# Transposing q, k and f on VectorE instead of TensorE in a fused attention and MLP kernel

## The chip, the cores and the metric

One Trainium2 chip, one of its cores. The metric is device time of one execution in microseconds (us). The core has TensorE (PE) for matmuls and transposes into PSUM, VectorE (DVE), ScalarE (ACT), GpSimd (POOL) and SyncE (SP); SP issues nearly all loads here. Each engine works through its own list of instructions in order and waits at semaphores.

## The reference, cut to what matters

Batch 4, 8 heads, 768 tokens, head width 48. A gated linear attention is followed by two mixing MLPs over 384 channels.

```python
f = 1.0 / (1.0 + np.exp(-f_logit))
for t in range(S):
    state = f[:, :, t, :, None] * state + np.einsum('bhd,bhe->bhde', k[:, :, t], v[:, :, t])
    y[:, :, t] = np.einsum('bhd,bhde->bhe', q[:, :, t], state)
...
h = xt @ U @ V                      # first MLP, x = y of all heads
u = x + h.transpose(0, 2, 1)
x = u + np.maximum(u @ w_ch1, 0.0) @ w_ch2
...
theta = x @ w_theta                 # second MLP
y = w_tok_r @ (x * cos(theta)) + w_tok_i @ (x * sin(theta))
u = x + y
out = u + np.maximum(u @ w_ch, 0.0)
```

## The kernel before, in words

The attention runs in chunks of 128 tokens (six per batch, C = 6), with two heads side by side in 128 partitions (four pairs, NP = 4), so it needs q, k and the gates with the head width on partitions and the tokens along the free axis. They are loaded with tokens on partitions (`load`, L380, one DMA of 1,024 rows of 192 bytes each) and transposed on TensorE against an identity matrix into two PSUM banks, `ring_r`.

A chunk c goes through these steps, each of which is a group of instructions on several engines:

- f: four transposes of the gate logits (L1040), then ScalarE takes exp(-f) into `decay` (L605).
- G: VectorE adds 1 (L771) and makes the running product by four scans (L777).
- L and K: ScalarE takes the logarithm (L611) and the exponential of its negative (L614) into `keep`. Each change between Ln and Exp is a table load.
- N: VectorE refines `keep` by one Newton step (L784, L787).
- qk: four transposes each of q and k (L1049), which VectorE multiplies by `keep` and `decay` on the way out (L792, L796).
- A: four transposes of the scaled keys (L1059), which ScalarE copies to `kback` (L618), and 16 score matmuls (L1066), masked by VectorE (L803).
- y: outputs from state and scores (L1084, L1090), the state's increment (L1099), and the state update on VectorE (L816, L821).

Batch 0 goes through these steps alone (list `ALONE`). After that a loop runs three times: in it TensorE does the first MLP of batch b ("up" steps of nine matmuls, "dn" steps of twelve, at L1022 to L1024) with the attention of batch b + 1 between. Where each attention step stands among the ups and dns is written out once by `spread`, which gives each step in the list `ATTENTION` some room (`ROOM`) counted in TensorE's time; all engines follow this one order. The steps h, v and t ("lead" and "tail") lead from the attention's output to the MLP's input. Each up leaves `ring_m` (three banks) through ScalarE (hh, L640) and VectorE (hl, L854); each third dn through VectorE (L860), from where ScalarE stores it. A last iteration without attention and then the second MLP, again a loop over batches, follow.

SP loads f and then q, k, v of each chunk in this order, each as soon as the transposes two chunks earlier have freed its slot; v waits for the state's increment of an earlier chunk. In the first stage SP also loads the gate logits of batches 1 to 3 once more (`gate_raw`) for a test of how far the gates decay, and the weights.

Of the kernel before, what the change touches and what calls it, by code (L numbers as in the profile page):

```python
# [14 lines left out]
P = 128  # L15
# [31 lines left out]
ATTENTION = [("f", 0), ("G", 0), ("f", 1), ("G", 1), ("L", 0), ("K", 0), ("N", 0)]  # L47
ALONE = [("f", 0), ("G", 0), ("L", 0), ("f", 1), ("G", 1), ("K", 0), ("N", 0)]
for _c in range(C):
    _f = [("f", _c + 2), ("G", _c + 2)] * (_c + 2 < C)  # L50
    _l, _k, _n = ([(_kind, _c + 1)] * (_c + 1 < C) for _kind in ("L", "K", "N"))
    _y = [("y", _c - 1)] * (_c > 0)
    if _c == 0:
        ATTENTION += [("qk", _c)] + _l + _k + [("A", _c)] + _f + _n
# [5 lines left out]
ATTENTION_KINDS = ("f", "G", "L", "K", "N", "qk", "A", "y")  # L60
# [35 lines left out]
ROOM = {"f": 2, "G": 3, "L": 3, "K": 4, "N": 2, "qk": 4, "A": 4, "y": 4, ("K", 1): 6}  # L96
# [21 lines left out]
def iteration(more):  # L118

    if not more:  # L120
# [5 lines left out]
    for s in spread(UP0[first:] + DN[0] + UP1, ATTENTION, PE_NS, ROOM):  # L126
# [16 lines left out]
R_INDEX = {s: n for n, s in enumerate([(fill, s[1]) for s in ATTENTION for fill in R_FILLS.get(s[0], [])]  # L143
                                      + LEAD + TAIL)}
NR = len(R_INDEX)

LEAD_HI = {s: n for n, s in enumerate(s for s in R_INDEX if s[0] == "t" or s == ("h", 1))}
# [3 lines left out]
assert NM % MB == 0 and NR % 2 == 0  # L151


def r_done(a, fill, c=None):

    if c is None:
        return NR * a + R_INDEX[fill] + 1
    return NR * a - NR * (c < 0) + R_INDEX[(fill, c % C)] + 1

AHEAD = 3

# [33 lines left out]
def program(nc, q, k, v, f_logit, U, V, w_ch1, w_ch2, w_theta, w_tok_r, w_tok_i, w_ch, out):  # L201
# [4 lines left out]
    with ctx:  # L206
# [22 lines left out]
        with one:  # L229
# [9 lines left out]
            q_in = sb("q_in", [P, NXS, H, 64], FP32, one)  # L239
            k_in = sb("k_in", [P, NXS, H, 64], FP32, one)  # L240
            f_in = sb("f_in", [P, NXS, H, 64], FP32, one)
# [3 lines left out]
            excess = sb("excess", [P, NP, P], FP32, one)  # L245
# [6 lines left out]
            x_tile = sb("x_tile", [P, C, DM], FP32, one)  # L252
            u_tile = sb("u_tile", [P, C, DM], FP32, one)
            uw = sb("uw", [P, C, R], FP32, one)
            h_part = sb("h_part", [P, HALF], FP32, one)
            add_parts = sb("add_parts", [P, 2, 3, R], FP32, one)

            vw = sb("vw", [R3, S], F32R, one)
            h1 = sb("h1", [R3, DM], F32R, one)
            with ExitStack() as raw:  # L260
                vw_raw = sb("vw_raw", [R3, S], FP32, raw)
            x2_out = sb("x2_out", [P, NXS, DM], FP32, one)
# [56 lines left out]

        def pairs(t):  # L320
# [8 lines left out]
        s_qk = [sem(f"qk_loaded{n}") for n in range(NXS)]  # L329
        s_v = [sem(f"v_loaded{n}") for n in range(3)]  # L330
# [15 lines left out]
        s_x2 = [sem(f"x2_stored{n}") for n in range(NXS)]  # L346
# [32 lines left out]
        def _(sp):  # L379
            def load(a, c, src, dst, loaded):  # L380
                rows = slice(c * P, (c + 1) * P)
                sp.dma_start(dst[:, c % 2, :, 0:D],
                             src[bass.ds(a, 1), :, rows, :].rearrange("a h s d -> s (a h) d")
                             ).then_inc(loaded[c % 2], 16)

            def load_f(a, c):
                if not (isinstance(a, int) and a == 0 and c < 2):
                    sp.wait_ge(pe_r, r_done(a, "f", c - 2))
                load(a, c, f_logit, f_in, s_f)

            def load_qkv(a, c):
                if not (isinstance(a, int) and a == 0 and c < 2):
                    sp.wait_ge(pe_r, r_done(a, "k", c - 2))
                load(a, c, q, q_in, s_qk)
                load(a, c, k, k_in, s_qk)
                if c == 2 and not isinstance(a, int):
                    sp.wait_ge(pe_y, C * a)
                elif c >= 3 or not isinstance(a, int):

                    sp.wait_ge(pe_s, NST * a + (c - 2 if c >= 3 else c - 1))  # L400
                sp.dma_start(v_in[:, c % 3, :, :],
                             v[bass.ds(a, 1), :, c * P:(c + 1) * P, :].rearrange("a h s d -> s (a h) d")
                             ).then_inc(s_v[c % 3], 16)
# [6 lines left out]
            for n in range(NXS):  # L410
                sp.sem_inc(s_x2[n], 16)
                sp.sem_inc(s_out[n], 16)

            load_f(0, 0)
            for c in range(C - 1):
                load_f(0, c + 1)
                load_qkv(0, c)
            load_gate(1)
            load_qkv(0, C - 1)
# [37 lines left out]
            sp.wait_ge(dve_r, NR * B)  # L457
# [4 lines left out]
            def load_x2(b, k):  # L462
                rows = slice(k * P, (k + 1) * P)
                if not isinstance(b, int):
# [4 lines left out]
            def load_xr(b, k):  # L469
                rows = slice(k * P, (k + 1) * P)  # L470
                if not isinstance(b, int):
# [6 lines left out]
            for n in range(NXS):  # L478
                sp.wait_ge(s_x2[n], 16 * (1 + C // 2))
            for kk in range(C):  # L480
                load_x2(0, kk)

            sp.wait_ge(dve_m, NM * B + M_FREE)
            for n in range(NXS):
                sp.wait_ge(s_x2[n], 16 * (1 + B * C // 2))
# [9 lines left out]
            with sp.Fori(0, B - 1) as b:  # L495
# [12 lines left out]
        def _(pool):  # L508
# [42 lines left out]
            first(0)  # L551
            for n in range(3):
# [6 lines left out]
            with pool.Fori(1, B) as b:  # L559
# [31 lines left out]
            with pool.Fori(0, B - 1) as b:  # L591
# [5 lines left out]
        def _(act):  # L597
            def attention(a, step):
                kind, c = step
                if kind == "f":  # L600
                    act.wait_ge(pe_r, r_done(a, "f", c))
                    if c >= 2 or not isinstance(a, int):

                        act.wait_ge(dve_r, r_done(a, "k", c - 2))
                    act.activation(decay[:, c % 2, :, :], pairs(ring_r[R_INDEX[step] % 2]), ACT.Exp, scale=-1.0  # L605
                                   ).then_inc(act_e, 1)
                elif kind == "L":
                    act.wait_ge(dve_g, C * a + c + 1)
                    if c >= 3 or not isinstance(a, int):
# [9 lines left out]
                elif kind == "y":  # L619
                    act.wait_ge(pe_y, C * a + c + 1)  # L620
                    if not isinstance(a, int):
# [4 lines left out]
            def lead(a, step):  # L626
                n, i = R_INDEX[step], step[1]
                if step == ("h", 1):
                    act.wait_ge(pe_r, NR * a + n + 1)
                    act.activation(h1[:, :], ring_r[n % 2][0:R3, 0:DM], ACT.Copy).then_inc(act_lead, 1)  # L630
                elif step[0] == "t":
                    act.wait_ge(pe_r, NR * a + n + 1)
# [3 lines left out]
            def mix_mlp(b, step):  # L636
# [4 lines left out]
                elif step[0] == "dn" and step[3] == 2:  # L641
# [3 lines left out]
                                  .rearrange("a s d -> s a d"), x2_out[:, tile % 2:tile % 2 + 1, :]  # L645
                                  ).then_inc(s_x2[tile % 2], 16)
# [67 lines left out]
            with act.Fori(0, B - 1) as b:  # L714
                for ahead, step in iteration(True):
                    if step[0] in ATTENTION_KINDS:
                        attention(b + 1, step)
                    elif step in R_INDEX:
# [3 lines left out]
            for _, step in iteration(False):  # L722
                if step in FRONT_UNDER:
                    second_act(0, step, 0)
                elif step in R_INDEX:
# [9 lines left out]
            with act.Fori(0, B - 1) as b:  # L735
# [600 lines left out]
```

## Time and profile before

| | |
|---|---|
| median of 3 runs | 759.37 us (759.17 to 760.91) |
| the profiled execution | 759.84 us, of which its span is 758.2 us |
| mean granted TensorE clock | 0.982 of 2.4 GHz |
| PE busy | 718.4 us (95%), 5634 matmuls |
| DVE busy | 398.2 us (53%) |
| ACT busy | 285.9 us (38%) |
| POOL busy | 120.8 us (16%) |
| loads on SP's queue | 117872 packets, 47.59 MB, 28.1% of 16 engines' span |

The profile is one execution. Matmuls are pipelined: a matmul's duration overlaps the next one's, so the time that a group takes of TensorE's list is read from the chain of waits, where the pieces lie end to end. The first 80 us are batch 0's attention and the weights; the loop's three iterations go from 80 to 421 us; the second MLP starts near 517.

### The profile page before, as it was taken

To read this page: it belongs to the slowest core of one execution; us is meant where nothing else is said; L and a number is where in the kernel's file an instruction comes from. 1 tells how busy PE (TensorE), PEld (TensorE's weight loads), DVE (VectorE), ACT (ScalarE), POOL (GpSimd) and SP (SyncE) were. 2 spreads that over 40 slices of the span, in tenths; PEclk is the share of its full clock that TensorE was granted. 3 is DMA by queue.
4 is the path that set the end of the run, shared out by engine and by line. 5 is a ranking of instruction groups with operands and counts; after the bars stand their busy time and mean duration, and the time that the engine had idled before them with its cause. 6 is when DMAs were issued, how large, how long until landed. Compare 5 with 4: busy or idle time off the path is not lost.

```text
span 758.2 us, 14792 instructions
## 1 busy us (share of the span) xinstructions
PE 718.4 (95%) x5634; PEld 684.7 (90%) x5634; DVE 398.2 (53%) x782; ACT 285.9 (38%) x464; POOL 120.8 (16%) x114
## 2 busy tenths in 40 slices
PE   3775899999999999999999999997999999999998
PEld 2663899999999999999999999997999999999998
DVE  4887475672375672375672412465465355446314
ACT  5672364541364541264541212354332332233311
POOL 1006700000000000000000000016442442442330
PEclk9997799999999999999999999998999999999999
DMA  9599325230125240135200180013104004102101
GB/s 135 112 202 309 47 45 105 54 74 11 35 45 102 53 74 11 34 49 99 42 2 15 50 321 22 11 43 105 31 8 150 21 10 133 43 10 88 38 1 62
DMA packets 121384, 53.12 MB, mean 70 GB/s; under 512 B 102417, under 2 KB 119313, under 8 KB 121329
## 3 DMA queue, kind: packets, MB, share of 16 engines
q1 hardware_dynamic: 117872, 47.59, 28.1%
q10 hardware_dynamic: 3456, 4.72, 1.9%
q8 instruction: 44, 0.72, 0.4%
q14 instruction: 12, 0.09, 0.0%
HBM read 42.86 MB, written 9.44 MB: 69 GB/s over the span
## 4 chain that ended last, share of the span: by engine, by line
PE 87%; DVE 6%; ACT 2%; DMA 2%; issue 2%; SPq 1%; DVEq 0%; ACTq 0%
PE bank L1022 23%; PE bank L1024 22%; PE bank L1023 22%; PE bank L1066 3%; PE bank L1090 3%; PE bank L1049 2%; PE bank L1200 2%; PE bank L1084 2%; DMA gate_raw<-in_f_logit_dram 2%; PE bank L1059 1%; PE bank L1132 1%; PE bank L1099 1%; PE bank L1040 1%; DVE decay L777 1%; PE bank L1179 1%
## 5 line engine op out<-in xcount | busy, mean ns | idle before, releaser
L570 POOL TENSOR_TENSOR zf<-xa,sincos 128x384 f32<-128x384 f32 x48 | 49.2, 1047 | 525.2 <-PE bank L1024 416.0
L1022 PE MATMUL bank<-uth,w1h 128*128 128x384 f32 x288 | 101.4, 352 | 2.9 <-DVE x_out L860 1.7
L1022 PE MATMUL bank<-w2h,hh 128*128 128x384 f32 x288 | 101.4, 352 | 0.0
L1022 PE MATMUL bank<-zh,wth 128*128 128x384 f32 x288 | 99.9, 347 | 0.0
L1024 PE MATMUL bank<-uth,w1l 128*128 128x384 f32 x288 | 97.1, 337 | 0.0
L1024 PE MATMUL bank<-zh,wtl 128*128 128x384 f32 x288 | 97.0, 337 | 0.0
L1023 PE MATMUL bank<-utl,w1h 128*128 128x384 f32 x288 | 97.0, 337 | 0.0
L1023 PE MATMUL bank<-zl,wth 128*128 128x384 f32 x288 | 96.9, 337 | 0.0
L1024 PE MATMUL bank<-w2h,hl 128*128 128x384 f32 x288 | 96.6, 336 | 0.0
L1023 PE MATMUL bank<-w2l,hh 128*128 128x384 f32 x288 | 96.5, 335 | 0.0
L640 ACT ACTIVATE hh<-bank 128x384 fp32r<-128x384 f32 x96 | 46.8, 488 | 128.2 <-PE bank L1024 128.2
L854 DVE SCALAR_TENSOR_TENSOR hl<-bank,hh 128x384 fp32r<-128x384 f32 x96 | 53.0, 555 | 79.2 <-ACT hh L640 79.2
L1022 PEld LDWEIGHTS bank<-uth,w1h 128*128 128x128 f32 x288 | 54.6, 190 | 5.5 <-issue 2.4
L1022 PEld LDWEIGHTS bank<-w2h,hh 128*128 128x128 f32 x288 | 54.1, 188 | 2.5 <-issue 0.9
L1023 PEld LDWEIGHTS bank<-utl,w1h 128*128 128x128 f32 x288 | 54.8, 190 | 0.0
L1022 PEld LDWEIGHTS bank<-zh,wth 128*128 128x128 f32 x288 | 54.7, 190 | 0.0
L1023 PEld LDWEIGHTS bank<-zl,wth 128*128 128x128 f32 x288 | 54.7, 190 | 0.0
L1024 PEld LDWEIGHTS bank<-zh,wtl 128*128 128x128 f32 x288 | 54.5, 189 | 0.0
L1024 PEld LDWEIGHTS bank<-uth,w1l 128*128 128x128 f32 x288 | 54.5, 189 | 0.0
L1023 PEld LDWEIGHTS bank<-w2l,hh 128*128 128x128 f32 x288 | 54.2, 188 | 0.0
L1024 PEld LDWEIGHTS bank<-w2h,hl 128*128 128x128 f32 x288 | 54.1, 188 | 0.0
L580 POOL TENSOR_TENSOR zl<-zf,zh 128x768 fp32r<-128x768 f32 x24 | 44.1, 1840 | 23.2 <-ACT zh L674 21.1
(130 smaller groups left out, 1285.1 us busy)
## 6 DMA issues: line engine op xcount, KB each, us to landing
f_in<-in_f_logit_dram SPq DMA_DIRECT2D x24, 192.0 KB, 4.2
q_in<-in_q_dram SPq DMA_DIRECT2D x24, 192.0 KB, 3.2
k_in<-in_k_dram SPq DMA_DIRECT2D x24, 192.0 KB, 3.9
v_in<-in_v_dram SPq DMA_DIRECT2D x24, 192.0 KB, 4.0
w_raw<-in_moe_w_ch_dram SPq DMA_DIRECT2D x6, 768.0 KB, 16.6
x_spill<-x_out ACTq DMA_DIRECT2D x24, 192.0 KB, 2.0
xa<-x_spill SPq DMA_DIRECT2D x24, 192.0 KB, 3.0
xr<-x_spill SPq DMA_DIRECT2D x24, 192.0 KB, 3.0
```

The costliest lines, as they stand in the source:

```text
L570: ins = pool.tensor_tensor(zf[:, k % 2, i, :], xa[:, k % C, :], sincos[k % 2][:, i, :], ALU.mult)
L580: pool.tensor_tensor(zl[:, k % C, :, :], zf[:, k % 2, :, :], zh[:, k % C, :, :].bitcast(FP32), ALU.subtract).then_inc(pool_zl, 1)
L640: act.activation(hh[:, step[2], :], ring_m[n % MB][:, 0:TT], ACT.Relu).then_inc(act_hi, 1)
L854: dve.scalar_tensor_tensor(hl[:, f, :], got[:, 0:TT], 0.0, hh[:, f, :].bitcast(FP32), ALU.max, ALU.subtract).then_inc(dve_m, 1)
L1022: pe.matmul(out_ap, wh, xh, start=start, stop=False)
L1023: pe.matmul(out_ap, wh, xl, start=False, stop=False)
L1024: return pe.matmul(out_ap, wl, xh, start=False, stop=stop)
L1049: ins = pe.transpose(to[:, p * P:(p + 1) * P], src[:, slot, 2 * p:2 * p + 2, :].rearrange("p h d -> p (h d)"), ident[:, :])
L1066: ins = pe.matmul(to[j][:, p * P:(p + 1) * P], kd[rows, slot, p, :], qd[rows, slot, p, :], start=True, stop=True)
L1084: pe.matmul(bank_y[toks, 2 * D * p:2 * D * (p + 1)], qd[:, slot, p, toks], state[:, p, :], start=True, stop=False)
L1090: ins = pe.matmul(bank_y[toks, D * h:D * (h + 1)], scores[:, j, p, toks], v_in[:, c % 3, h, :], start=(c == 0), stop=(c == 0 or j == 1))
L1200: ins = pe.transpose(to[:, kk * P:(kk + 1) * P], src[:, kk * P:(kk + 1) * P], ident[:, :])
```

## The change

For batches 1 to 3, q, k and f are loaded in blocks of 32 tokens by 32 (or 16) of the head width, so that one VectorE instruction that transposes each 32x32 block of a 128x512 tile gives the layout needed. Two chunks (a pair) are loaded together: 16 DMAs for each of f, q and k, of 32 partitions each. The step f becomes a VectorE transpose into `decay`, on which ScalarE then works in place; a new step T, after N, transposes q and k into `qd` and `kd`; qk multiplies them in place. Batch 0 stays on TensorE. The blocks' unused columns are set once by GpSimd.

With it: the loops over batches are unrolled; the first eight steps of batches 2 and 3 (f0, G0, f1, G1, L0, K0, N0, T0) are placed among the last dn steps of the iteration before (`BEGIN`); `ROOM` and the order within a chunk change; A does its scores before the keys' transposes, in batch 0 too; N uses `kd` as its scratch in place of `excess`; the first MLP's output is written over `u_tile`; SP's order of loads changes, the first pair of batch 1 standing right behind the weights.

```diff
-        ATTENTION += [("qk", _c)] + _y + _l + [("A", _c)] + _f + _k + _n
+        ATTENTION += [("qk", _c)] + _l + _y + [("A", _c)] + _f + _k + _n + _t
+BEGIN = 8
-ROOM = {"f": 2, "G": 3, "L": 3, "K": 4, "N": 2, "qk": 4, "A": 4, "y": 4, ("K", 1): 6}
+ROOM = {"f": 3, "G": 5, "L": 3, "K": 4, "N": 4, "T": 4, "qk": 6, "A": 5, "y": 0, ("y", C - 1): 6, ("A", 0): 16, ("T", 5): 7}
...
     for n, s in enumerate(DN[1]):
         out.append((0, s))
         out += [(1, x) for x in LEAD_AT[n]]
+        if b < B - 2 and 1 <= n <= BEGIN:
+            out.append((2, ATTENTION[n - 1]))
...
+            def load_blocks(a, c, src, dst, loaded):
+                half = pair(a, c) % 2
+                for i in range(4):
+                    wide = 32 if i % 2 == 0 else D - 32
+                    for p in range(NP):
+                        rows = src[a, 2 * p + i // 2, c * P:(c + 2) * P, 32 * (i % 2):32 * (i % 2) + wide]
+                        sp.dma_start(dst[32 * i:32 * i + 32, p, 8 * half:8 * half + 8, 0:wide],
+                                     rows.rearrange("(j r) d -> r j d", r=32)).then_inc(loaded[half], 16)
+            def load_pair(a, c):
+                n = pair(a, c)
+                if n < 2:
+                    sp.wait_ge(pe_r, r_done(0, "f", C - 1))
+                else:
+                    sp.wait_ge(dve_ft, 2 * (n - 1))
+                load_blocks(a, c, f_logit, f_blk, s_fb)
+                if n < 2:
+                    sp.wait_ge(pe_r, r_done(0, "k", C - 1))
+                else:
+                    sp.wait_ge(dve_kt, 2 * (n - 1))
+                load_blocks(a, c, q, q_blk, s_qkb)
+                load_blocks(a, c, k, k_blk, s_qkb)
...
+            ahead = [(a, c) for a in range(1, B) for c in range(0, C, 2)]
+            load_pair(*ahead[0])
             sp.wait_ge(dve_flag, 1)
...
-            with sp.Fori(0, B - 1) as b:
-                for c in range(C):
-                    load_f(b + 1, c)
-                    load_qkv(b + 1, c)
+            for n, (a, c) in enumerate(ahead):
+                if n + 1 < len(ahead):
+                    load_pair(*ahead[n + 1])
+                load_v(a, c)
+                load_v(a, c + 1)
...
+            for n, (blk, value) in enumerate(((f_blk, 60.0), (q_blk, 0.0), (k_blk, 0.0))):
+                for i in (1, 3):
+                    pool.memset(blk[32 * i:32 * i + 32, :, :, D - 32:32], value).then_inc(pool_pads, 1)
...
+                if kind == "f" and later(a):
+                    if c == 0 and a == 1:
+                        dve.wait_ge(pool_pads, 2)
+                    dve.wait_ge(s_fb[pair(a, c) % 2], 16 * 16 * (pair(a, c) // 2 + 1))
+                    dve.transpose(decay[:, c % 2, :, :], block_chunk(f_blk, a, c)).then_inc(dve_ft, 1)
...
+                elif kind == "T":
+                    dve.wait_ge(dve_k, C * a + c + 1)
+                    dve.wait_ge(s_qkb[pair(a, c) % 2], 2 * 16 * 16 * (pair(a, c) // 2 + 1))
+                    dve.wait_ge(pe_y, C * a + c - 1)
+                    dve.transpose(qd[:, c % 2, :, :], block_chunk(q_blk, a, c))
+                    dve.transpose(kd[:, c % 2, :, :], block_chunk(k_blk, a, c)).then_inc(dve_kt, 1)
+                elif kind == "qk" and later(a):
+                    n = C * (a - 1) + c + 1
+                    dve.wait_ge(dve_kt, n)
+                    dve.tensor_tensor(qd[:, c % 2, :, :], qd[:, c % 2, :, :], keep[:, c % 3, :, :], ALU.mult)
+                    dve.tensor_tensor(kd[:, c % 2, :, :], kd[:, c % 2, :, :], decay[:, c % 2, :, :], ALU.mult
+                                      ).then_inc(dve_qk, 1)
...
-            with pe.Fori(0, B - 1) as b:
-                for ahead, step in iteration(True):
+            for b in range(B - 1):
+                for ahead, step in iteration(b):
```

The new order of a middle chunk of batches 2 and 3, ups and dns among it: A1, dn, f3, G3, dn, K2, N2, dn, T2, qk2, dn, L3, y1, A2; and later A3, up, f5, up, G5, up, K4, N4, up, T4, up, qk4, up, L5, y3, A4. The opening of batch 1: f0, up, G0, up, f1, G1, up, L0, K0, up, N0, T0, up, qk0, up, L1, K1, up, A0. There, before, L0 stood ahead of the third up.

## Rows read from the trace of the kernel before

**Rows 1.** Windows: stretch and its length, busy us of each engine, granted clock, DMA.
```profile
194.70:308.10 113.40, 112.15 (x1025) 106.22 (x1024) 62.21 (x128) 45.81 (x72) 0.00 (x0) 1.00 0.28 53
205.20:286.00 80.80, 80.45 (x822) 75.67 (x821) 51.92 (x108) 40.57 (x62) 0.00 (x0) 1.00 0.37 67
286.00:308.10 22.10, 22.10 (x148) 21.17 (x147) 5.18 (x10) 2.39 (x5) 0.00 (x0) 1.00 0.06 19
```
**Rows 2.** Groups by line and shape on TensorE, 194.7 to 308.1: busy us, mean ns.
```profile
L1049 PE MATMUL bank<-ident,k_in 128*128 128x128 f32 x24 | 3.7, 278 | 0.0
L1049 PE MATMUL bank<-ident,q_in 128*128 128x128 f32 x24 | 3.6, 272 | 0.0
L1040 PE MATMUL bank<-ident,f_in 128*128 128x128 f32 x24 | 3.6, 272 | 0.0
```
**Rows 3.** The chain of waits, second iteration: start, us, what.
```profile
205.37 0.44 PE bank L1040 x4
...
218.45 0.65 PE bank L1059 x4
...
225.03 0.87 PE bank L1049 x8
...
258.20 0.37 PE bank L1022
...
259.97 0.44 PE bank L1040 x4
...
263.53 0.89 PE bank L1049 x8
...
271.51 0.44 PE bank L1059 x4
```
**Rows 4.** Waits of TensorE at 194-198, 308-312 and in the opening at 218.
```profile
PE bank L1022 <- DVE x_out L860: 0.9, 1, 0.9
...
PE bank L1022 <- DVE x_out L860: 0.8, 1, 0.8
...
PE bank L1059 <- DVE kd L796: 0.4, 1, 0.4
```
**Rows 5.** Groups by line and shape on VectorE, whole span.
```profile
L899 DVE TENSOR_SCALAR turn<-turn 128x384 f32<-128x384 f32 x24 | 18.8, 785 | 0.8
...
L792 DVE TENSOR_TENSOR qd<-bank,keep 128x512 f32<-128x512 f32 x24 | 16.5, 686 | 1.9
...
L771 DVE TENSOR_SCALAR decay<-decay 128x512 f32<-128x512 f32 x24 | 10.1, 422 | 30.1 <-ACT decay L605 30.1
```
**Rows 6.** Timeline of VectorE after A(3): start, us, what.
```profile
260.53 0.56 DVE L854 SCALAR_TENSOR_TENSOR hl<-bank,hh 128x384 fp32r<-128x384 f32 x1 [1.01 <-ACT hh L640]
262.82 0.56 DVE L854 SCALAR_TENSOR_TENSOR hl<-bank,hh 128x384 fp32r<-128x384 f32 x1 [1.73 <-ACT hh L640]
263.29 0.42 DVE L771 TENSOR_SCALAR decay<-decay 128x512 f32<-128x512 f32 x1
...
267.01 0.69 DVE L792 TENSOR_TENSOR qd<-bank,keep 128x512 f32<-128x512 f32 x1
267.62 0.68 DVE L796 TENSOR_TENSOR kd<-bank,decay 128x512 f32<-128x512 f32 x1
```
**Rows 7.** Timeline of ScalarE in the same chunk.
```profile
260.51 1.28 ACT L605 ACT_TABLE_LOAD   x1
```
**Rows 8.** DMA issues on SP, min/median/max ns; and the weights' last issue.
```profile
L382 SPq DMA_DIRECT2D q_in<-in_q_dram x24: 367/373/1144, 2.3 to 364.6; - x24
...
L474 SPq DMA_DIRECT2D xr<-x_spill x24: 328/333/947, 509.4 to 702.0; - x24
...
54.18 8.70 SPq L429 DMA_DIRECT2D w_raw<-in_moe_w_ch_dram  x1
```
**Rows 9.** Window of the loads of one batch.
```profile
205.00:283.00 78.00, 77.65 (x770) 73.17 (x769) 50.72 (x107) 40.13 (x60) 0.00 (x0) 1.00 0.39 70
```
**Rows 10.** The chain of waits in batch 0's attention.
```profile
15.37 1.12 PE bank L1059 x4
...
24.32 0.59 PE bank L1059 x4
...
33.51 0.59 PE bank L1059 x4
```

More of the change, by code:

```diff
@@ L115, in spread, with iteration @@
     return out + pieces[done:]
-def iteration(more):
-    if not more:
+def iteration(b):
+    if b == B - 1:
         cost = {"dn": 1}
@@ L150, with r_number, pair, later @@
 MB = 3
-assert NM % MB == 0 and NR % 2 == 0
+assert NM % MB == 0
+def r_number(a, fill):
+    return R_FIRST[fill] if a == 0 else len(R_FIRST) + len(R_LOOP) * (a - 1) + R_LOOP[fill]
 def r_done(a, fill, c=None):
     if c is None:
-        return NR * a + R_INDEX[fill] + 1
-    return NR * a - NR * (c < 0) + R_INDEX[(fill, c % C)] + 1
+        return r_number(a, fill) + 1
+    return r_number(a - (c < 0), (fill, c % C)) + 1
+def pair(a, c):
+    return (C // 2) * (a - 1) + c // 2
 AHEAD = 3
+def later(batch):
+    return not isinstance(batch, int) or batch > 0
 def second(last):
@@ L391, in load_qkv, with load_f @@
[L391 to L402, printed above, removed]
-                             ).then_inc(s_v[c % 3], 16)
+            def load_f(c):
+                if c >= 2:
+                    sp.wait_ge(pe_r, r_done(0, "f", c - 2))
+                load(c, f_logit, f_in, s_f)
@@ L558, in _ @@
                                        ).then_inc(pool_w, 1)
-            with pool.Fori(1, B) as b:
+            for b in range(1, B):
                 first(b)
@@ L590, in _ @@
             second_pool(0, FRONT_UNDER + FRONT)
-            with pool.Fori(0, B - 1) as b:
+            for b in range(B - 1):
                 second_pool(b, second(False))
@@ L713, in _ @@
                 lead(0, step)
[L714 to L715 removed]
+            for b in range(B - 1):
+                for ahead, step in iteration(b):
                     if step[0] in ATTENTION_KINDS:
[L717 to L718 removed]
+                        attention(b + ahead, step)
+                    elif step in LEAD + TAIL:
                         lead(b + ahead, step)
@@ L734, in _ @@
             act.activation(chh[:, :, :], ch_raw[:, :, :], ACT.Copy).then_inc(act_ch, 1)
-            with act.Fori(0, B - 1) as b:
+            for b in range(B - 1):
                 for step in second(False):
@@ L985, in _ @@
                     w1_low(2)
-            with dve.Fori(0, B - 1) as b:
-                for ahead, step in iteration(True):
+            for b in range(B - 1):
+                for ahead, step in iteration(b):
                     if step[0] in ATTENTION_KINDS:
-                        attention(b + 1, step)
-                    elif step in R_INDEX:
+                        attention(b + ahead, step)
+                    elif step in LEAD + TAIL:
                         lead(b + ahead, step)
@@ L1007, in _ @@
                               ).then_inc(dve_ch, 1)
-            with dve.Fori(0, B - 1) as b:
+            for b in range(B - 1):
                 for step in second(False):
@@ L1053, in attention @@
                 elif kind == "A":
-                    pe.wait_ge(dve_r, r_done(a, "k", c))
-                    if c < C - 1:
-                        if begun or c > 0:
-                            pe.wait_ge(act_kb, NST * a + c)
-                        for p in range(NP):
-                            ins = pe.transpose(bank_kb[:, p * P:(p + 1) * P], kd[:, slot, p, :], ident[:, :])
-                        ins.then_inc(pe_kb, 1)
+                    if later(a):
+                        pe.wait_ge(dve_qk, C * (a - 1) + c + 1)
+                    else:
+                        pe.wait_ge(dve_r, r_done(0, "k", c))
                     to = [ring("scores0"), ring("scores1")]
@@ L1069, in attention @@
                                 ins.then_inc(pe_r, 1)
+                    if c < C - 1:
+                        if begun or c > 0:
+                            pe.wait_ge(act_kb, NST * a + c)
+                        for p in range(NP):
+                            ins = pe.transpose(bank_kb[:, p * P:(p + 1) * P], kd[:, slot, p, :], ident[:, :])
+                        ins.then_inc(pe_kb, 1)
                 elif kind == "y":
@@ L1285, in _ @@
             pe.wait_ge(dve_w1, 3)
-            with pe.Fori(0, B - 1) as b:
-                for ahead, step in iteration(True):
+            for b in range(B - 1):
+                for ahead, step in iteration(b):
                     if step[0] in ATTENTION_KINDS:
-                        attention(b + 1, step)
-                    elif step in R_INDEX:
+                        attention(b + ahead, step)
+                    elif step in LEAD + TAIL:
                         lead(b + ahead, step)
@@ L1307, in _ @@
             pe.wait_ge(dve_w, len(W_INDEX))
-            with pe.Fori(0, B - 1) as b:
+            for b in range(B - 1):
                 for step in second(False):
```

203 lines of the change are left out of this document (120 added, 83 removed).

## Prediction

> **What bounds the kernel now.** I read the stretches by stage first. In the two middle iterations TensorE is busy 112.15 of 113.40 us, VectorE 62.2 and ScalarE 45.8 [rows 1]. So an iteration is as long as TensorE's list of work, and work taken off that list shortens it, as long as nothing else comes due late. The averages hide a tighter place: of VectorE's 62 us, 51.9 lie in the 80.8 us of the attention steps [rows 1]. Next the groups by line give the transposes of f, q and k, 24 instructions each per batch [rows 2]. Their 272 to 278 ns are durations of overlapping instructions; what they take of the list is in the chain of waits, 0.44 us for four (f) and 0.87 to 0.89 for eight (q, k) [rows 3]. The waits of TensorE show how little else can be won in the loop: 0.9 and 0.8 us at the two returns of the loop, 0.4 at the batch's first scores [rows 4].
>
> **The change, part by part.**
>
> *Transposes off TensorE.* Per batch six f groups (6 x 0.44 = 2.64) and six q,k groups (6 x 0.87 = 5.22), 7.86 us; over batches 1 to 3, 23.6 us [rows 3]. This is all on the path.
>
> *Loops unrolled.* The two returns go: 0.9 + 0.8 = 1.7 us [rows 4].
>
> *Transposes onto VectorE.* Three instructions of 128x512 f32 per chunk, 18 per batch. The trace has no such instruction. From below: a one-input 128x512 takes 422 ns; from above: the dearest streaming row, 785 ns for 384 columns, gives 785 x 512/384 = 1.05 us [rows 5]. Nearest in shape and traffic is the two-input 128x512 at 686 ns; issued back to back, qd and kd start 0.60 us apart [rows 5, 6]. I take 0.60, 1.2 for q and k together. The sum is 18 x 0.60 = 10.8 us per batch, on an engine with 29 us idle in the attention stretch; so it fits on average, and the question is what it does to the order.
>
> The Trainium skill (VectorE: DVE Perf Modes, The three transpose paths) gives 311 ns for one 128x128 bf16 block transpose on VectorE and 390 on TensorE. No run so far shows the first; for the second the trace has 0.11 us of list time. Four times 311 ns would be 1.24 us an instruction, an estimate from that page, and by it the result would be the slower rival below.
>
> *One steady chunk, from one batch's A(3) to A(4).* Before: A(3) ends at 258.20 and A(4) begins at 271.51, 13.3 us of list; kd is ready at 268.3 (267.62 + 0.68), 10.1 after A(3) [rows 3, 6]. Slack 3.2 us. In the new order (A3, six ups with f5, G5, K4, N4, T4, qk4, L5 among them, y3, A4) the list loses 0.44 + 0.87 = 1.3. VectorE's line gets longer in three places. First, f's transpose stands behind the hl that starts at 260.53, and ScalarE waits for it; the table load that began at 260.51 [rows 7] begins 1.2 later (0.5 of hl, 0.6, a handover). Second, two more hl (0.47 from start to start, as where G follows hl at 263.29 [rows 6]) now stand before qk. Third, T's 1.2. Together 3.3 us. 3.2 - 1.3 - 3.3 = -1.4: TensorE waits about 1.4 us here. Between A(1) and A(2), among the dn steps, the same count comes out near zero (f is late by 0.6, T by 1.2, no hl, against a slack of 3.2 less 1.3). I allow 2.0 us of waits per batch for batches 2 and 3 (1.4 here, the rest for the small misses), and 2.6 for batch 1, whose order puts only three to five matmul groups between A(2), A(3) and A(4) (1.1 and 1.5).
>
> *The opening of batch 1.* Before, from f0's transposes (205.37) to A(0) (218.45) are 13.1 us, of which ups take 7 x 1.56 = 10.9 (two ups fill 260.41 to 263.53), transposes 1.75, waiting 0.4 [rows 3, 4]. This stretch is the chain f, exp, scan, Ln, Exp, N, qk. For batch 1 it stays where it was; T0 adds 1.2, and L0 now comes one up later on ScalarE (about 1.4): A(0) at 15.6 us, while the list has 10.9. So this stretch gets 2.5 us longer.
>
> *Batches 2 and 3 begun a stage sooner.* Eight steps move into the last dn steps of the iteration before, where VectorE is at 5.2 of 22.1 us [rows 1]; they add 2 x (0.60 + 1.75) + 1.5 + 1.2 = 7.4 us there, and ScalarE, at 2.4, gets two table loads, Ln and three exps, some 6 us. Only one dn in three needs VectorE, and between v, t and the dn they leave 2 us each time; their loads were issued behind T(3) of the batch before, some 40 us earlier. Cost nothing; if that cover were gone, it would be up to their 7.4 us a batch. Gain: the 0.4 us of waiting, twice.
>
> *q, k, f loaded in blocks.* Per pair of chunks 48 DMAs of 256 pieces (128 or 64 bytes) instead of 6 of 1024 (192 bytes); 432 in all, on SP, where v's loads stand behind them. An issue took 0.33 us with 128 pieces a DMA and 0.37 with 1024 [rows 8]; with 0.04 between, 48 take 18 us, three pairs 55 us of a batch's 106. For the data, 24 loads of 1024 pieces kept 16 engines busy 0.39 of 78 us [rows 9], 487 us over 24,576 pieces, 20 ns each; a batch now has 36,864 + 6,144 pieces, 54 us. SP ends the weights at 62.9 (54.18 + 8.70) [rows 8]; two pairs bring it to about 100, and v of batch 1's first chunk, behind them, lands near 105. y(0) comes at 92 + 15.6 + 1.5 + 8.4, near 117. Cost nothing, with 12 us to spare. Later pairs are issued as soon as T has freed their slot, a pair (some 35 us) ahead of their f. New on VectorE are the waits of f and T for these loads: were one late, the next hl would stand behind it, and TensorE behind the hl, three banks further on.
>
> The Trainium skill (DMA: Bandwidth & Descriptors, Specifications) has transfers below 512 bytes pay a read-modify-write. The 20 ns above already contain what 192 bytes pay; what 64 bytes pay no row shows.
>
> *A's scores ahead of its kd transposes.* In batch 0 the scores are on the path and the transposes before them need not be: 1.12, 0.59 and 0.59 us in chunks 0 to 2 [rows 10]. The loads of the decay gates that end this stage are issued behind y(1) and y(2). I take 1.7 (the first two); bounds 0 (the transfers fill the time anyhow) and 2.3.
>
> *Other edits.* Pad memsets on GpSimd stand before the w2 casts, about 8 us, with 20 us to spare until dn; x2 from u_tile in place and kd as scratch add waits on stores and outputs long done.
>
> **Sum**, against this execution's own 759.84 us (span 758.2; the median of the runs shown is 759.37): batch 1 saves 7.86 - 1.75 - 2.5 - 2.6 = 1.0; batches 2 and 3 save 7.86 + 0.4 - 2.0 = 6.3 each; returns 1.7; first stage 1.7. 759.8 - 17.0 = 742.8, say **743**.
>
> **Rivals.**
> *Nothing given back.* If VectorE's line keeps ahead everywhere, all of 23.6 + 0.8 + 1.7 + 2.3 is won: 731. For it: 29 us of idle VectorE. Against: the slack of 3.2 in the steady chunk.
> *The transposes are dear (the other side).* Place: VectorE's line between A(c) and A(c+1). Every 0.1 us more per instruction, over 54 of them all in that line, costs up to 5.4 us; the gain of 17 is gone at 0.60 + 0.31 = 0.91 us. At the upper bound of 1.05 the time is 743 + 24 = 767. For it: no row of a transpose. Against: rows of that shape at 0.60 to 0.69.
> *Loads come late.* At 0.60 us an issue, 96 of them from 62.9 take 58 us, and v of batch 1 lands near 125, 8 us after its y(0): 751. Above 0.72 an issue (150 in 106 us), or 40 ns a piece, loads bound every batch and it is slower than before. Against: 0.33 to 0.37 at any size [rows 8].
> *The order gives all back.* A further 1 us of waiting in each of 18 chunks makes 761. For it: three engines in order with a slack of 0 after the change.
>
> **Chances.** Forecast (736 to 750) 0.60; nothing given back 0.12; dear transposes 0.11; late loads 0.09, of which a third slower; all given back 0.08, half of it within the bound. 0.3%, some 2.3 us, is about what runs of this kernel can tell. Faster 0.60 + 0.12 + 0.06 = 0.78; same 0.04; slower 0.18. The range 731 to 761 leaves out the dear transposes and the worst of the loads.
>
> **What the changed profile would show.** VectorE transposes at about 0.65 us busy, 54 of them; no f or q,k matmuls after batch 0; iterations of about 113, 106 and 106 us; waits of TensorE at A for qd/kd, longest at batch 1's A(0), 4 to 5 us; no gap at the old returns; SP issues near 0.34. Wrong if a transpose takes 0.9 or more, if VectorE waits for DMA at f or T, or if iterations come near 105 with no waits.

## The result and the profile after

The changed kernel takes **755.41 us** (median of 4 runs, 755.09 to 755.52) against 759.27 us before on the same chip (759.07 to 760.91): ratio 0.994, 95% interval 0.9923 to 0.9956. It is faster by 3.9 us (0.5%), where the sum had 17.0. The profiled execution took 755.32 us, its span is 753.6 us and its mean granted clock 0.973 of 2.4 GHz (0.982 before).

First, where along the kernel the time went. The stages are cut at the first up of the first MLP and at the three places where the sums h0 of the next batch begin on TensorE (`x_tile,uw`). TensorE's timeline of the kernel after: start, us, what.

```profile
76.78 0.66 PE L1119 MATMUL bank<-uth,w1h 128*128 128x384 f32 x1 [1.26 <-DVE utl L940]
...
184.51 1.18 PE L1219 MATMUL bank<-x_tile,uw 128*32 128x192 f32 x24
...
289.58 1.18 PE L1219 MATMUL bank<-x_tile,uw 128*32 128x192 f32 x24
...
394.72 1.18 PE L1219 MATMUL bank<-x_tile,uw 128*32 128x192 f32 x24
```

The same rows of before:

```profile
80.64 0.69 PE L1022 MATMUL bank<-uth,w1h 128*128 128x384 f32 x1 [1.17 <-DVE utl L842]
...
174.56 1.18 PE L1116 MATMUL bank<-x_tile,uw 128*32 128x192 f32 x24
...
288.03 1.18 PE L1116 MATMUL bank<-x_tile,uw 128*32 128x192 f32 x24
...
401.43 1.18 PE L1116 MATMUL bank<-x_tile,uw 128*32 128x192 f32 x24
```

The spans end at 758.2 (before) and 753.6 (after). The differences give the stages:

| stretch, us | before | after | gain | forecast |
|---|---|---|---|---|
| start to first up | 80.64 | 76.78 | 3.9 | 1.7 |
| batch 1 (first up to h0) | 93.92 | 107.73 | -13.8 | 1.0 |
| batch 2 | 113.47 | 105.07 | 8.4 | 7.15 |
| batch 3 | 113.40 | 105.14 | 8.3 | 7.15 |
| rest (last part of the first MLP, second MLP) | 356.77 | 358.88 | -2.1 | 0 |

(7.15 is the forecast's 6.3 for the batch and half of the 1.7 for the returns.) So the first stage and batches 2 and 3 gained more than forecast. The rest lost 2.1 us, and batch 1 fell 14.8 us short of the forecast. TensorE's waits, over the whole span, say what batch 1 waited for: engine, line, what it waited for, then us in total, times, longest.

```profile
PE bank L1187 <- DMA v_in<-in_v_dram: 7.7, 2, 6.1
PE bank L1163 <- DVE kd L885: 7.6, 12, 2.6
...
PE bank L1193 <- DMA v_in<-in_v_dram: 5.3, 1, 5.3
...
PE bank L1119 <- DVE hl L952: 2.8, 3, 1.5
```

13.0 us are waits for v; in the trace of before TensorE has no such wait. They stand at y(0), y(2) and y(4) of batch 1, 5.3, 1.6 and 6.1 us. A transfer that is late was either moved slowly or issued late. The timeline of SP's queue decides between the two: start, us, line, what, xcount.

```profile
48.45 10.67 SPq L488 DMA_DIRECT2D w_raw<-in_moe_w_ch_dram  x3
59.17 14.27 SPq L448 DMA_DIRECT2D f_blk<-in_f_logit_dram  x16
73.49 7.85 SPq L448 DMA_DIRECT2D q_blk<-in_q_dram  x16
81.38 9.42 SPq L448 DMA_DIRECT2D k_blk<-in_k_dram  x16
91.86 7.72 SPq L448 DMA_DIRECT2D f_blk<-in_f_logit_dram  x16
99.62 7.85 SPq L448 DMA_DIRECT2D q_blk<-in_q_dram  x16
107.51 8.93 SPq L448 DMA_DIRECT2D k_blk<-in_k_dram  x16
116.49 1.08 SPq L431 DMA_DIRECT2D v_in<-in_v_dram  x2
...
142.33 1.08 SPq L431 DMA_DIRECT2D v_in<-in_v_dram  x2
...
169.59 1.08 SPq L431 DMA_DIRECT2D v_in<-in_v_dram  x2
```

SP issues without a pause. From 59.17 to 116.49 it puts out 96 block loads, 0.60 us each, before the first v of batch 1; TensorE is at y(0) at 114.5 and goes on at 119.75. The block loads of f (those of q and k have the same median), and then the time that all 432 took to land:

```profile
L448 SPq DMA_DIRECT2D f_blk<-in_f_logit_dram x144: 315/451/1955, 59.2 to 312.6; - x144
...
DMA to landing us min/median/max: 1.7/2.1/9.4
```

An issue takes 0.45 us in the median, some four times as long now and then, where [rows 8] have 0.33 to 0.37. The data themselves are quick: 2.1 us from issue to landing, with the DMA engines 0.37 to 0.69 busy in the windows below. What was late is the issue. The pauses cost more than their length, as the windows show: stretch, length, busy us by engine, granted clock, DMA share, GB/s. First batch 2 whole, then the two stretches at and behind the long pauses.

```profile
184.50:289.60 105.10, 102.52 (x957) 98.35 (x956) 72.94 (x152) 46.16 (x72) 0.00 (x0) 1.00 0.37 57
...
117.00:122.00 5.00, 2.25 (x42) 2.25 (x44) 0.00 (x0) 0.25 (x1) 0.00 (x0) 0.52 0.69 115
...
172.00:178.00 6.00, 5.22 (x74) 5.13 (x76) 1.04 (x3) 0.49 (x1) 0.00 (x0) 0.50 0.54 76
```

After a pause of 5 to 6 us TensorE works at the lower of its two levels, 1.2 GHz, for some microseconds. Beside [rows 1], batch 2 shows what the change was to do: VectorE 72.9 us where it had 62.2, and a stretch 8.4 us shorter. The groups on VectorE between 80 and 395 us give the price of the transposes (busy us, mean ns, idle us before):

```profile
L879 DVE STREAM_TRANSPOSE qd<-q_blk 128x512 f32<-128x512 f32 x18 | 12.7, 705 | 0.3
L844 DVE STREAM_TRANSPOSE decay<-f_blk 128x512 f32<-128x512 f32 x18 | 12.6, 702 | 0.1
...
L880 DVE STREAM_TRANSPOSE kd<-k_blk 128x512 f32<-128x512 f32 x18 | 12.0, 669 | 0.0
```

### The profile page after: what moved, and what is told of

The parts are those of the page before. It is cut to its first block, busy times and chain, and to the rows that moved or that the text cites. A ratio compares the mean times of both kernels' runs of the same rounds, so it can differ in the third digit from the quotient of the medians.

```text
span 753.6 us, 13451 instructions
## 1 busy us (share of the span) xinstructions
PE 696.0 (92%) x5418; PEld 665.7 (88%) x5418; DVE 432.2 (57%) x854; ACT 287.0 (38%) x464; POOL 123.0 (16%) x120
## 4 chain that ended last, share of the span: by engine, by line
PE 61%; SPq 16%; DVE 13%; ACT 5%; issue 3%; DMA 1%; ACTq 0%; DVEq 0%
PE bank L1119 17%; PE bank L1121 17%; PE bank L1120 17%; SPq L448 13%; PE bank L1303 2%; PE bank L1163 2%; DVE decay L858 2%; DVE hl L952 1%; SPq L488 1%; DVE kd L868 1%; PE bank L1193 1%; ACT L671 1%; PE bank L1187 1%; DVE qd L879 1%; DVE qd L884 1%
## 5 line engine op out<-in xcount | busy, mean ns | idle before, releaser
L1119 PE MATMUL bank<-uth,w1h 128*128 128x384 f32 x288 | 99.1, 344 | 4.0 <-DVE hl L952 2.8
L1119 PE MATMUL bank<-w2h,hh 128*128 128x384 f32 x288 | 99.4, 345 | 0.0
## 6 DMA issues: line engine op xcount, KB each, us to landing
w_raw<-in_moe_w_ch_dram SPq DMA_DIRECT2D x6, 768.0 KB, 15.5
```

The costliest lines, as they stand in the source:

```text
L1119: pe.matmul(out_ap, wh, xh, start=start, stop=False)
```

## The experiments

**1. v off SP's queue.** ScalarE issues v's loads of batches 1 to 3; the first two stay on SP, ahead of the blocks.

```diff
+            load_v(1, 0)
+            load_v(1, 1)
...
-                load_v(a, c)
-                load_v(a, c + 1)
...
                     act.activation(kback[:, :, :], pairs(bank_kb), ACT.Copy).then_inc(act_kb, 1)
+                    if later(a) and c + 2 < C:
+                        load_v(a, c + 2)
+                    elif later(a) and a + 1 < B:
+                        load_v(a + 1, 0)
```

> All v loads of batches 1 to 3 leave SP's queue (the first two stand before the block loads, the others are issued by ScalarE). Theory A, v was late because it stood behind 48 issues of block loads a pair on SP: TensorE's waits for v (13.0 us) and the half clock after them go, the first sum of the loop's second batch (h0) comes near 167 instead of 184.6, and the time is 736 to 741 us. Theory B, the small pieces keep the DMA engines busy and v's data is late whoever issues it: waits for v stay above 3 us and the time is above 747. Theory C, batch 1 is slow because of VectorE's opening chain and the clock: less than 6 us is won, 749 or more.

739.66 us (739.31 to 742.32), ratio 0.9736 (0.9712 to 0.9761). Batch 1 takes 91.86 us, 15.9 less than after; batches 2 and 3 take 105.14 and 105.16, as after. Its first up and its first h0 sums:

```profile
77.56 0.66 PE L1133 MATMUL bank<-uth,w1h 128*128 128x384 f32 x1 [1.26 <-DVE utl L954]
...
169.42 1.18 PE L1233 MATMUL bank<-x_tile,uw 128*32 128x192 f32 x24
```

TensorE's waits for v are gone; what is left is VectorE's:

```profile
PE bank L1177 <- DVE kd L899: 9.1, 14, 2.6
...
PE bank L1133 <- DVE hl L966: 2.8, 3, 1.5
```

All block loads still pass SP at the same rate (q's first sixteen again in 7.85 us), so neither their data nor VectorE was the cause: it was v's place behind them. 13.0 of the 15.9 us are the waits. The other 2.9 fit the lower clock after them: in the two windows at the pauses 2.25 and 5.22 busy us ran at 0.52 and 0.50, which is some 3.7 us lost (an estimate), while batch 1's waits for kd are 1.3 us longer here (4.3 for 3.0). Whether v on SP, but ahead of each pair, would have done as well was not tried.

**2. Only the first two v loads moved ahead of the blocks** on SP, the others left.

```diff
+            load_v(1, 0)
+            load_v(1, 1)
...
-                load_v(a, c)
-                load_v(a, c + 1)
+                if n > 0:
+                    load_v(a, c)
+                    load_v(a, c + 1)
```

> Only v of batch 1's first two chunks is moved ahead of the block loads, on SP; the rest stays behind them. Theory A: the wait at y(0) (5.3 us) and its half clock go, but SP's list is as long as before, so the later waits for v (7.7 us) stay or grow: 748 to 753 us. Theory B: the wait at y(0) stays. If the first wait causes the later ones, all go and the time is below 742.

756.59 us (754.85 to 758.55), ratio 0.9953 (0.9936 to 0.997): no gain over the kernel after, and slower than the 748 to 753 expected. The wait at y(0) is gone and the later ones have grown:

```profile
PE bank L1190 <- DMA v_in<-in_v_dram: 12.2, 3, 8.7
```

So it is no matter of one load: until batch 1 is done, SP's list as a whole is behind. Batch 1 takes 110.06 us, 2.3 more than after; part of that is a lower clock behind A(0) (0.68 and 0.90 from 105 to 113 us, where after has 1.00), which experiment 5 shows as well.

**3. Batch 0 with its kd transposes ahead of the scores again** (the new order kept for batches 1 to 3).

```diff
+                    if later(a):
+                        scores_mm()
+                        keys_back()
+                    else:
+                        keys_back()
+                        scores_mm()
```

> Batch 0 alone gets back the order in which the keys' transposes stand ahead of the scores. The prediction gave this edit 1.7 us: then the first up comes at 78.5 instead of 76.8, and the time is 757.1. If the whole gain of the first stage (3.9 us) is its doing, the first up comes near 80.6 and the time is 759.3, less what a later start of the loads costs. If the gain came from the order of SP's loads, nothing changes: 755.4.

758.95 us (755.17 to 761.67), ratio 0.9973 (0.9951 to 0.9995). The first up:

```profile
80.94 0.66 PE L1119 MATMUL bank<-uth,w1h 128*128 128x384 f32 x1 [1.26 <-DVE utl L940]
```

The kernel after has it at 76.78 and the one before at 80.64: the whole gain of the first stage is this order. How large it is depends on the execution. In the nine profiles with the new order the first up lies between 76.47 and 78.81 (median 77.56), in the three with the old one between 80.64 and 80.94, so the gain is 3.4 us by the medians and 1.8 to 4.5 at the ends. The expected 757.1 and 759.3 us are too close for the times to decide between them.

**4. The kernel before with its loops unrolled**, nothing else.

```diff
-            with pe.Fori(0, B - 1) as b:
+            for b in range(B - 1):
```

> The kernel before with its loops over batches unrolled and nothing else. The prediction has 1.7 us for the loop's two returns on TensorE: 757.6 us. If straight code is dearer to fetch, slower than 759.3; if the other engines' returns counted too (SP, VectorE, the second MLP's loop), faster than 757.

756.65 us (754.53 to 758.16), ratio 0.9951 (0.9931 to 0.9971). The three batches take 92.70, 111.30 and 111.30 us, 1.2, 2.2 and 2.1 less than before; the rest takes 358.4 where it had 356.8. Unrolling gains more than the two returns of [rows 4], and the rest is 1.6 us longer; experiment 5 takes that apart. TensorE's 0.4 us at the first scores of batches 1 to 3, which [rows 4] show for one of them, are gone too. Where the remainder of the gain comes from was not traced.

**5. The second MLP's loop rolled up again** on all engines (one of five is shown), on top of experiment 1.

```diff
-            for b in range(B - 1):
+            with pe.Fori(0, B - 1) as b:
                 for step in second(False):
```

> The kernel with v's loads on ScalarE's queue (739.66 us), with the loop over the batches of the second MLP rolled up again on all engines; the first loop stays unrolled. Theory (the unrolled form itself costs the second MLP time): from the last h0 sums to the end 357.8 us goes back to 356.7 to 357.0, the batches from 60.75 to 60.43 us; 738.2 to 738.9. Rival (the loss is the granted clock at the stage's start): the stretch stays within 0.3 us of 357.8.

740.29 us (737.64 to 741.7), ratio 0.9732 (0.9711 to 0.9754): not to be told from experiment 1. In its profile the stretch from the last h0 sums to the end is 357.14 us against 357.88, and the distance from the first to the last `xr` on VectorE 187.0 against 187.8. First this run, then experiment 1 (the times at the end of a line are first and last start):

```profile
L993 DVE TENSOR_TENSOR xr<-bank,xr x24: 557/558/559, 543.1 to 730.1; 128x384 f32<-128x384 f32 x24
...
L993 DVE TENSOR_TENSOR xr<-bank,xr x24: 547/558/558, 540.0 to 727.8; 128x384 f32<-128x384 f32 x24
```

The second distance is the steadier one: it is 187.0 to 187.1 in the three profiles with the rolled loop (before, this run and experiment 10) and 187.7 to 187.9 in the nine with the unrolled form. So the unrolled form costs some 0.8 us in the second MLP. The stretch to the end scatters more than that with the same unrolled loop, from 357.12 (experiment 8) to 358.88 us (after), so what remains of the 2.1 us lies within the scatter.

The same profile shows how far batch 1 scatters. From the first up to the h0 sums it has the code of experiment 1 and the same waits for kd and hl (7.0 and 7.1 us), yet it takes 94.80 us (77.72 to 172.52) for 91.86. What differs is the granted clock, in the first ups (0.50 and 0.78 for 0.64 and 1.00 in the first two stretches of 4 us) and behind A(0). This run, then experiment 1:

```profile
105.00:109.00 4.00, 2.30 (x21) 2.08 (x21) 3.37 (x8) 1.65 (x3) 0.00 (x0) 0.80 0.41 50
109.00:113.00 4.00, 4.00 (x21) 4.00 (x20) 3.27 (x9) 1.23 (x2) 0.00 (x0) 0.78 0.67 98
...
105.00:109.00 4.00, 3.80 (x33) 3.68 (x34) 2.99 (x6) 1.39 (x3) 0.00 (x0) 1.00 0.48 67
109.00:113.00 4.00, 4.00 (x25) 4.00 (x24) 3.14 (x8) 0.00 (x0) 0.00 (x0) 1.00 0.58 82
```

So a difference of up to 3 us in batch 1 between two single profiles need not come from an edit. The 15.9 us of experiment 1 stand clear of it, and there the clock in the first ups and behind A(0) is that of after.

**6. One more transpose per chunk**, its result overwritten, on top of experiment 1.

```diff
+                    dve.transpose(kd[:, c % 2, :, :], block_chunk(q_blk, a, c)).then_inc(dve_more, 1)
                     dve.transpose(qd[:, c % 2, :, :], block_chunk(q_blk, a, c))
+                    dve.wait_ge(dve_more, C * (a - 1) + c + 1)
```

> The kernel with v's loads on ScalarE's queue (739.66 us), with one more transpose of a 128x512 block per chunk on VectorE, thrown away: 18 x 0.65 = 11.7 us more in its line, nothing else changed. Theory (no slack left in the steady chunk, as the forecast reckoned): nearly each chunk's scores come that much later, 14 to 18 x 0.65 = 9 to 12 us slower, 749 to 752. Rival (VectorE's 30 us idle hide it): under 2 us slower, 740 to 742.

749.76 us (747.24 to 752.42), 10.1 more. The three batches are 97.43, 108.09 and 108.16 us long, 5.6, 2.95 and 3.0 more than in experiment 1, and the waits for kd, 9.1 us there, are now

```profile
PE bank L1180 <- DVE kd L902: 17.6, 15, 3.2
```

In batches 2 and 3, where the granted clock is 1.00 in both profiles, six added transposes of 0.63 us from start to start (3.8 us) cost 3.0 us: about 80% comes out as time. Of batch 1's 5.6 us only 2.5 are waits for kd; behind A(0) the clock is 0.50 and 0.73 here (105 to 113 us), where experiment 1 has 1.00. So the chunk has next to no slack left, and VectorE's 32 idle us per batch hide little, since they lie elsewhere.

**7. The 18 needless copies removed.** In the loop of before, `if isinstance(a, int)` kept a copy of decay's last column to batch 0; unrolled, every batch is an integer, and each N got one (157 ns).

```diff
-                    if isinstance(a, int):
+                    if not later(a):
                         dve.tensor_copy(ends[:, c, :], decay[:, c % 2, :, P - 1]).then_inc(dve_ends, 1)
```

> The kernel with v's loads on ScalarE's queue (739.66 us), less the 18 copies of decay's last column (0.14 to 0.16 us each) that unrolling put into VectorE's line for batches 1 to 3; batch 0 keeps its six. Theory (VectorE's line ends last before the scores): TensorE's waits for kd, 9.1 us in 14 places, shrink by most of 14 x 0.15, so 1.5 to 2.5 us faster, 737.2 to 738.2. Rival (the line has slack): the waits stay and the time is within 0.5 us of 739.7.

739.51 us (738.21 to 740.59), ratio 0.9731 (0.9712 to 0.9751): the time alone doesn't tell it from experiment 1. In the profile batches 2 and 3 take 104.77 and 104.79 us, 0.37 less each, and the waits for kd are 7.9 us in 12 places: the direction of the theory, with half its size or less.

**8. Batch 1 opened sooner**: f(0), G(0) and f(1) among the first four ups, on top of experiment 1.

```diff
+OPEN = {("v", 4): ("f", 0), ("v", 5): ("G", 0), ("t", 4): ("f", 1)}
...
+        if b == 0 and s in OPEN:
+            out.append((1, OPEN[s]))
```

> The kernel with v's loads on ScalarE's queue (739.66 us), with batch 1's steps f(0), G(0), f(1) put among the first four up steps of the stage instead of behind the fifth, so that the decay chain of batch 1 starts some 7 us sooner. Theory (the chain from f to the first scores is what TensorE waits for at batch 1's opening): the waits of 2.6 (kd) and 2.8 us (hl) there shrink to under 1.5 in all, 735 to 737. Rival (the q and k blocks of batch 1 land too late for an earlier start, or the waits only move on to the next scores): within 1 us of 739.7.

744.91 us (744.56 to 746.5), ratio 0.9804 (0.9785 to 0.9822): 5.3 us slower, where neither theory had it more than 1 us slower. Counted from the first up (78.81 here, 77.56 in experiment 1), f(0) starts 5.2 us sooner (85.73 for 89.67), yet kd's product starts only 1.8 sooner (103.88 for 104.47). VectorE's timeline shows the first loss:

```profile
85.73 0.70 DVE L864 STREAM_TRANSPOSE decay<-f_blk 128x512 f32<-128x512 f32 x1
...
88.91 0.84 DVE L868 TENSOR_SCALAR decay<-decay 128x512 f32<-128x512 f32 x1
89.79 2.33 DVE L878 TENSOR_TENSOR_SCAN decay<-decay,cap 128x128 f32<-128x128 f32 x4
```

In experiment 1 the same G takes 0.42 and 1.37 us, at 91.92. Until 91.2 GpSimd is still splitting the weights:

```profile
88.47 1.00 POOL L631 TENSOR_TENSOR w2l<-w_raw,w2h 128x384 fp32r<-128x384 f32 x1
89.42 0.70 POOL L629 CAST w2h<-w_raw 128x384 fp32r<-128x384 f32 x1
90.20 1.01 POOL L631 TENSOR_TENSOR w2l<-w_raw,w2h 128x384 fp32r<-128x384 f32 x1
```

The second loss: f(1)'s transpose then stands behind G(0) on VectorE (92.96), and L(0) behind f(1)'s exp on ScalarE. With three steps placed by hand, `spread` put A(0) two ups sooner, so TensorE waits 4.3 us there instead of 2.6; TensorE's waits for VectorE in batch 1 grow from 7.1 to 10.3 us. The windows show the third loss, the clock:

```profile
101.00:105.00 4.00, 0.38 (x4) 0.39 (x5) 4.00 (x8) 3.70 (x5) 0.00 (x0) 0.80 0.40 48
105.00:109.00 4.00, 4.00 (x25) 3.78 (x24) 1.32 (x3) 0.60 (x1) 0.00 (x0) 0.50 0.42 52
```

Batch 1 is 6.4 us longer than in experiment 1 (98.28 for 91.86), of which 3.2 us are the waits; the clock accounts for most of the other half, and part of it came without this edit in experiment 5.

**9. Ln ahead of f(1)**: batch 1's opening where it was (f(0) behind the fifth up, A(0) behind the twelfth), its order and the room of its steps changed, on top of experiment 7.

```diff
+OPENING = [("f", 0), ("G", 0), ("L", 0), ("f", 1), ("K", 0), ("N", 0), ("T", 0), ("qk", 0), ("G", 1), ("A", 0), ("L", 1), ("K", 1)]
...
+    room = {**ROOM, **({("f", 0): 2, ("L", 0): 6, ("G", 1): 14, ("A", 0): 8} if b == 0 else {})}
+    steps = ATTENTION[BEGIN:] if b > 0 else OPENING + ATTENTION[len(OPENING):]
```

> The kernel with v's loads on ScalarE's queue and without the 18 needless copies (739.51 us); in the first stage alone, the steps that open batch 1 stand in another order: f(0) at the same place, but L(0) (Ln with its table load) ahead of f(1), K(0) one up step behind, G(1) behind qk(0). Theory (the chain f, exp, scan, Ln, Exp, kd, qd is what the first scores wait for, and two table loads in a row hold up hl): the waits there, 2.5 us for kd and 2.7 for hl, fall below 2 in all; batch 1's stretch from the first up to the h0 sums 91.7 to 88.5 to 90; 735.5 to 738. Rival (G(1), L(1), K(1), now 2 to 4 us later, make the second scores late instead): 739 to 740 with a wait of over 2 us at A(1).

737.56 us (736.5 to 738.88), ratio 0.9709 (0.9693 to 0.9725). VectorE's timeline there:

```profile
97.81 0.69 DVE L886 TENSOR_TENSOR kd<-decay,keep 128x512 f32<-128x512 f32 x1
...
101.55 0.68 DVE L903 TENSOR_TENSOR kd<-kd,decay 128x512 f32<-128x512 f32 x1
```

In experiment 1 these two start at 100.70 and 104.47, from an f(0) at about the same time (89.67, here 89.82). The waits of the stage fall from 6.7 us in experiment 7 (4.0 for kd, 2.7 for hl) to 5.2 (3.9 and 1.3): the one at A(0) to 0.7, while a later one grows to 1.5, as the rival had it, if with less than its 2 us. In the profiles the batch is as long as in experiment 7 (91.62 and 91.69), its first ups losing some 1.3 us more to the clock (0.50 and 0.80 in the first two stretches of 4 us, for 0.63 and 1.00). By the medians the kernel gains 2.0 us, by intervals that overlap. Most of what its profile gains (1.2 of 1.6 us) lies in the first stage, which this edit does not touch. So the shorter waits are shown, and a gain in time is not.

**10. All together.**

> All that paid so far: v's loads on ScalarE's queue, no needless copies, the new order of batch 1's opening, and the second MLP's batches in a rolled loop again. If the parts add, the order's 2 to 4 us and the loop's 0.8: 734.7 to 737.2; if the order gains nothing, 738.5 to 739.5.

736.64 us (735.17 to 739.34), ratio 0.97 (0.9676 to 0.9724): 3% faster than the kernel before, and the lowest median of all. The time is where it would be if the parts added, but it cannot be told from experiment 9's. In its profile the second MLP has the 187.0 us of the rolled loop, and batch 1 takes 90.79 us, the shortest of all.

## Why the prediction was right or wrong

**The step that failed** is "q, k, f loaded in blocks ... Cost nothing, with 12 us to spare". It cost 15.9 us (experiment 1), all in batch 1: v for y(0), which was to land near 105 us, was issued at 116.49, and TensorE went on with it at 119.75. Three things in the step were wrong. An issue was priced at 0.37 + 0.04 us from loads of another form; the block loads take 0.45 + 0.04, with outliers. The first sixteen stand behind 768 KB weight loads and took 14.27 us, where q's sixteen behind them took 7.85; in experiment 1 the two v loads that stand there took 5.70 us. [rows 8] had a hint of it, a w_raw issue of 8.70 us, and the forecast counted that one but nothing for the loads behind it. Why issues there take longer was not tried. And only the first deadline was checked, v for y(0); v for y(4) stands behind the fourth pair, issued at 169.59, and was 6.1 us late.

On average the list still fits, with less room than forecast: three pairs take some 77 us, not 55, of a batch's 105. That is why batches 2 and 3 have no such wait. By then SP has caught up, and twice it waits for VectorE to free a slot:

```profile
SPq L448 <- DVE kd L880: 47.5, 2, 23.9
```

A list that fits on average was late from its start. The forecast named the wrong sign as well: VectorE was to wait for loads at f or T, and it was TensorE that waited, for v.

The forecast had this as a rival, "Loads come late", with its condition: 0.60 us an issue, and 0.60 is what the first 96 took. It was given 0.09, since rows of another load form spoke against it, and 8 us, since it priced one wait of three and not the clock after them. That 751 is nearer to the measured 755.4 than 743 is owes something to luck: the terms below that came out better hide part of the larger loss. The Trainium skill (DMA: Bandwidth & Descriptors, Issuing engines are not separate DMA queues) says that issuing from several engines saves only sequencer time, "usually small relative to the DMA itself". Here that time, 24.7 us a pair against 2.1 us for a load to land, was what made v late; the measurement decides.

**Right: VectorE's price and the steady chunk.** A transpose was taken at 0.60 us from start to start; q's and k's start 0.63 and 0.60 before the next instruction (102.21, 102.84, 103.44 in experiment 1), 0.67 to 0.70 busy. By the Trainium skill (VectorE: DVE Perf Modes, The three transpose paths) the estimate had been 1.24; the measurement decides. The waits of 2.0 us per batch in batches 2 and 3 were 2.2 and 2.4. That the slack is used up was worked out from three engines' orders, and experiment 6 shows it: some 80% of the added work comes out as time in batches 2 and 3. The price of dear transposes, "up to 5.4 us" for each 0.1 us on 54, would have been about 4.3 by that (an estimate).

**Right: the opening of batch 1.** A(0) was put 15.6 us behind f(0); in experiment 1 it is 15.5 (89.67 to 105.20). Its named cause, L(0) coming late on ScalarE, is what experiment 9 moved, and kd's product starts 2.9 us sooner there (101.55 for 104.47). The wait at A(0) was 2.6 us, not the 4 to 5 named; the other part of it stood before A(0), as two waits for hl of 1.5 and 1.1 us. So the length was right, and the place of the waits half right.

**Mis-sized terms**, both too small. The scores ahead of the kd transposes gave 3.9 us in the first stage (3.4 by the medians of experiment 3), not 1.7, and beyond the upper bound of 2.3. Against before, the scores of chunks 0, 1 and 2 start 1.1, 1.7 and 3.9 us sooner (15.29, 23.13, 30.15 for 16.42, 24.84, 34.03). Up to chunk 1 that is the forecast; chunk 2 gives 2.2 where its row has 0.59. The rest there is the clock: y(1), just ahead of these scores, takes 3.75 us before and 2.20 after. Its window before, then after:

```profile
30.00:33.50 3.50, 3.50 (x65) 3.45 (x62) 1.64 (x4) 2.94 (x4) 0.00 (x0) 0.56 0.64 115
...
28.00:30.20 2.20, 2.20 (x67) 2.15 (x66) 1.90 (x5) 1.43 (x2) 0.00 (x0) 1.00 0.49 96
```

Whether the order brought the higher clock is not shown: in experiment 3, with the old order, y(1) ran at 1.00 too; there the scores of chunk 1 came late (26.22 for 24.84), and those of chunk 2 started at 34.27.

Unrolling gave 1.2 to 2.2 us in each iteration, not 1.7 in all; the idle time at the return was counted, and the rest was not traced. What unrolling takes back in the second MLP, 0.8 us, was not forecast.

Without the failed step the sum was near: 743 forecast, 739.66 measured in experiment 1. By stages its span gains 3.1, 2.1, 8.3, 8.2 and -1.1 us, where 1.7, 1.0, 7.15, 7.15 and 0 were forecast; each stage but the last came out better than forecast.

## What to carry to other kernels

When a few large loads become many small ones, write the issuing queue out as a timetable from its first instruction, with what stands ahead of it still unissued, and check every consumer's deadline in it, not the first and not the average. Loads of another form give the price of an issue only as a guess, and a late load that stops TensorE costs the clock after it too. An engine with 30% idle time has little room if its work is a link of the chain: add one instruction per chunk and see how much of it comes out. And before a difference of 2 or 3 us between two profiles is put down to an edit, compare the granted clock of the stretch, and the same stretch in every other run that has the same code there.

## What the runs showed of the hardware that was not expected

- An issue on SP's queue of 256 pieces onto 32 partitions takes 0.45 us in the median, 0.31 to 1.96, more than [rows 8] have for 1024 pieces onto 128 partitions. What sets it was not tried.
- Four scans took 2.33 us while GpSimd worked and 1.37 without (experiment 8). The Trainium skill (SBUF — State Buffer, Who interferes with whom) has VectorE and GpSimd share a pair of SBUF ports as an exclusive lock; the rows agree at this one place, where no run took GpSimd's work away.
- After pauses of 4.3 to 6.1 us the granted clock was 0.50 to 0.52 for some 4 to 6 us; after the 2.6 us pause at batch 1's A(0) it stayed at 1.00 in experiment 1 and fell to 0.78 (109 to 113 us) in the profile of experiment 5, with the same code and the same waits. What decides between the two was not tried.
